# Top-k attention with two mixture layers on one core: deeper attention pipeline in a new order, and expert tiles of 128 tokens

### What does this kernel compute?

```python
scores = scale * np.matmul(q, k.transpose(0, 1, 3, 2))
kth = np.partition(scores, -top_k, axis=-1)[..., -top_k:-top_k + 1]
mask = scores >= kth
...
return np.matmul(attn, v).astype(np.float32)

# routed layer: N, D, E, F = (2304, 512, 8, 1024)
do_compute = skip_score > 0
...
xc = x[do_compute]
logits = xc @ w_gate
e_idx = np.argmax(logits, axis=1)
...
h = np.maximum(xc[mask] @ w1[e], 0.0)
y[mask] = gate_w[mask, None] * (h @ w2[e])
...
out[do_compute] = xc + y

# gated layer: 512 -> 1536 -> 512
g = x @ w_gate
silu = g * (1.0 / (1.0 + np.exp(-g)))
val = x @ w_val
return (silu * val @ w_out).astype(np.float32)
```

### Which lines change?

The scores get six buffers in place of three, and the exponents three in place of two; the last key chunk of the exponents is padded from 64 to 128 columns with zeros, so that all five chunks are transposed alike and copied by one instruction. The output of the product with V leaves the bank of the scores for the second bank of the transposes, and it runs over the 65 columns that are kept (130 in the middle tile). In a window TensorE takes the next scores first, then the transposes, then the work filled in, then the product; the last transpose waits until the output of the tile before is copied. ScalarE takes the exponent and the copy of the output ahead of the copy of the transposed probabilities. Expert tiles hold 128 tokens, and there are at most 16 in place of 20.

```diff
@@ -33,13 +33,14 @@
 HFC = FC // 2
 WP = 3
 WC = FC // WP
-XS = 96
+XS = 128
 XT = TOK // XS
-MT = XT + NE
+MT = (TOK + NE * (XS - 1)) // XS
 SLOTS = MT * XS
 TB = 3
 NB = TOK // TB
 QW = S + P
+SB = 6
 NEG = -3.0e38
 SCALE = float(D) ** -0.5
 
@@ -91,10 +92,10 @@
             w2c = sb("w2c", [P, EC, DM], F32, r)
         qk = [sb(f"qk{i}", [P, QW + S]) for i in range(2)]
         vb = [sb(f"vb{i}", [P, KC, 2, D + 1]) for i in range(2)]
-        sc = [sb(f"sc{i}", [P, S]) for i in range(3)]
-        ex = [sb(f"ex{i}", [P, S]) for i in range(2)]
+        sc = [sb(f"sc{i}", [P, S]) for i in range(SB)]
+        ex = [sb(f"ex{i}", [P, KC * P]) for i in range(3)]
         wk = [sb(f"wk{i}", [P, S]) for i in range(2)]
-        m8 = [sb(f"m8{i}", [P, TOPK]) for i in range(3)]
+        m8 = [sb(f"m8{i}", [P, TOPK]) for i in range(SB)]
         ngm = [sb(f"ngm{i}", [P, 1]) for i in range(2)]
         pT = [sb(f"pT{i}", [P, KC, P]) for i in range(2)]
         xu = sb("xu", [P, NT, H, D + 1])
...
@@ -148,9 +148,9 @@
                 wr = [sb(f"wr{i}", [P, 2, DC, P], F32, r2) for i in range(2)]
                 wh = [sb(f"wh{i}", [P, 2, DC, P], F32R, r2) for i in range(2)]
                 wl = [sb(f"wl{i}", [P, 2, DC, P], F32R, r2) for i in range(2)]
+                with ExitStack() as r3:
+                    yg = [sb(f"yg{i}", [P, DM], F32, r3) for i in range(2)]
                 th = [sb(f"th{i}", [P, NB], F32, r2) for i in range(2)]
-                us = [sb(f"us{i}", [P, NB], F32, r2) for i in range(2)]
-                yg = [sb(f"yg{i}", [P, DM], F32, r2) for i in range(2)]
             with ExitStack() as r2:
                 woh = sb("woh", [P, FC, DM], F32R, r2)
                 wol = sb("wol", [P, FC, DM], F32R, r2)
@@ -160,9 +160,10 @@
 
 
         psS = ctx.enter_context(nc.psum_tensor("psS", [P, 2, 512], F32))
-        psT = ctx.enter_context(nc.psum_tensor("psT", [P, 512], F32))
-        psU = ctx.enter_context(nc.psum_tensor("psU", [P, 512], F32))
-        psO = psS[:, 1, 512 - 2 * (D + 1):512]
+        psTU = ctx.enter_context(nc.psum_tensor("psTU", [P, 2, 512], F32))
+        psT = psTU[:, 0, :]
+        psTf = psTU[:, :, :].rearrange("p b f -> p (b f)")
+        psO = psTU[:, 1, 256:256 + 2 * (D + 1)]
         pA = ctx.enter_context(nc.psum_tensor("pA", [P, 512], F32))
         pB = ctx.enter_context(nc.psum_tensor("pB", [P, 512], F32))
         pC = ctx.enter_context(nc.psum_tensor("pC", [P, 512], F32))
@@ -175,6 +176,7 @@
         pool_seat = sem("pool_seat")
         sp_seat = sem("sp_seat")
         zero_ok = sem("zero_ok")
+        pads_zeroed = sem("pads_zeroed")
         scratch_zeroed = sem("scratch_zeroed")
         head_in = [sem(f"head_in{i}") for i in range(2)]
         scores_ready = sem("scores_ready")
@@ -382,14 +384,17 @@
             pool.dma_start(ys[0:SLOTS, :].rearrange("(p r) d -> p r d", p=P), zeros).then_inc(scratch_zeroed, 16)
             pool.dma_start(ys[SLOTS:SLOTS + 1, :], zeros[0:1, 0, :]).then_inc(scratch_zeroed, 16)
 
+            for i in range(3):
+                nc.gpsimd.memset(ex[i][:, S:KC * P], 0.0).then_inc(pads_zeroed, 1)
+
             def mask(n, p):
 
                 pool.wait_ge(exp_ready, n + 1)
                 pool.wait_ge(kth_ready, n + 1)
                 settled(pool, pool_seat)
-                nc.gpsimd.tensor_scalar(sc[p % 3][:, :], sc[p % 3][:, :], m8[p % 3][:, TOPK - 1:TOPK], None, ALU.is_ge).then_inc(mask_ready, 1)
+                nc.gpsimd.tensor_scalar(sc[p % SB][:, :], sc[p % SB][:, :], m8[p % SB][:, TOPK - 1:TOPK], None, ALU.is_ge).then_inc(mask_ready, 1)
                 pool.wait_ge(mask_ready, n + 1)
-                nc.gpsimd.tensor_tensor(ex[p % 2][:, :], sc[p % 3][:, :], ex[p % 2][:, :], ALU.mult).then_inc(probs_ready, 1)
+                nc.gpsimd.tensor_tensor(ex[p % 3][:, 0:S], sc[p % SB][:, :], ex[p % 3][:, 0:S], ALU.mult).then_inc(probs_ready, 1)
 
             def scatter(q):
 
@@ -476,20 +481,19 @@
         def _(act):
             def copy_scores(n, p):
                 act.wait_ge(scores_ready, n + 1)
-                wait(act, probs_ready, n - 2)
-                nc.scalar.activation(sc[p % 3][:, :].rearrange("p (a b) -> p a b", a=2), psS[:, :, 0:S // 2], ACT.Copy).then_inc(scores_copied, 1)
+                wait(act, probs_ready, n - SB + 1)
+                nc.scalar.activation(sc[p % SB][:, :].rearrange("p (a b) -> p a b", a=2), psS[:, :, 0:S // 2], ACT.Copy).then_inc(scores_copied, 1)
 
             def exponent(n, p):
                 act.wait_ge(rowmax_ready, n + 1)
-                nc.scalar.mul(ngm[p % 2][:, :], m8[p % 3][:, 0:1], -SCALE).then_inc(negmax_ready, 1)
-                wait(act, probsT_ready, n - 1)
+                nc.scalar.mul(ngm[p % 2][:, :], m8[p % SB][:, 0:1], -SCALE).then_inc(negmax_ready, 1)
+                wait(act, probsT_ready, n - 2)
                 act.wait_ge(negmax_ready, n + 1)
-                nc.scalar.activation(ex[p % 2][:, :], sc[p % 3][:, :], ACT.Exp, bias=ngm[p % 2][:, :], scale=SCALE).then_inc(exp_ready, 1)
+                nc.scalar.activation(ex[p % 3][:, 0:S], sc[p % SB][:, :], ACT.Exp, bias=ngm[p % 2][:, :], scale=SCALE).then_inc(exp_ready, 1)
 
             def copy_probsT(n, p):
                 act.wait_ge(probsT_ready, n + 1)
-                nc.scalar.activation(pT[p % 2][:, 0:KC - 1, :], psT[:, :].rearrange("p (c q) -> p c q", q=P), ACT.Copy)
-                nc.scalar.activation(pT[p % 2][0:KL, KC - 1, :], psU[0:KL, 0:P], ACT.Copy).then_inc(probsT_copied, 1)
+                nc.scalar.activation(pT[p % 2][:, :, :].rearrange("p c q -> p (c q)"), psTf[:, 0:KC * P], ACT.Copy).then_inc(probsT_copied, 1)
 
             def copy_out(n, h, t):
                 act.wait_ge(out_ready, n + 1)
@@ -500,15 +504,18 @@
                     o = int(t > MID) * (D + 1)
                     nc.scalar.activation(xu[:, t, ds(h, 1), :], psO[:, o:o + D + 1].unsqueeze(1), ACT.Copy).then_inc(out_copied, 1)
 
-            def body(b, h0, last, fill):
+            def body(b, h0, first, last, fill):
                 for p in WINDOWS:
                     if not (last and p + 1 >= BODY):
                         copy_scores(b + (p + 1), p + 1)
-                    copy_probsT(b + (p - 2), p - 2)
                     if not (last and p >= BODY):
                         exponent(b + p, p)
-                    copy_out(b + (p - 2), h0 + (p - 2) // NT, (p - 2) % NT)
+                    if not (first and p == 2):
+                        copy_out(b + (p - 3), h0 + (p - 3) // NT, (p - 3) % NT)
+                    copy_probsT(b + (p - 2), p - 2)
                     fill(p - 2)
+                if last:
+                    copy_out(b + (BODY - 1), h0 + 1, NT - 1)
 
             def router_tiles(q, ts):
                 for t in ts:
@@ -596,9 +603,10 @@
             exponent(0, 0)
             copy_scores(2, 2)
             exponent(1, 1)
-            with act.Fori(0, ITS - 1) as it:
-                body(it * BODY, it * 2, False, lambda w: None)
-            body((ITS - 1) * BODY, (ITS - 1) * 2, True, lambda w: None)
+            body(0, 0, True, False, lambda w: None)
+            with act.Fori(1, ITS - 1) as it:
+                body(it * BODY, it * 2, False, False, lambda w: None)
+            body((ITS - 1) * BODY, (ITS - 1) * 2, False, True, lambda w: None)
 
 
             q, b = sems[0], H * NT
@@ -647,10 +655,10 @@
 
             act.wait_ge(q["xn_ready"], NT)
             for it in range(2):
-                body(b + it * BODY, 2 * it, False, experts_beside(it))
+                body(b + it * BODY, 2 * it, it == 0, False, experts_beside(it))
             late_experts(q)
             for i in range(2):
-                body(b + (2 + i) * BODY, 2 * (2 + i), i == 1, gated_beside(i))
+                body(b + (2 + i) * BODY, 2 * (2 + i), False, i == 1, gated_beside(i))
             for u in range(BESIDE - U0, BESIDE):
                 tanh_and_split(u)
 
...
@@ -850,13 +858,13 @@
             def gate_unit(q, fc, par, tb):
                 n, b = TB * fc + tb, (par * TB + tb) % 2
                 dve.wait_ge(q["tanh_ready"], n + 1)
-                nc.vector.scalar_tensor_tensor(out=us[b][:, :], in0=th[b][:, :], scalar=1.0, in1=(pA, pC)[b][:, 0:NB], op0=ALU.add, op1=ALU.mult).then_inc(q["g_used"], 1)
+                nc.vector.scalar_tensor_tensor(out=th[b][:, :], in0=th[b][:, :], scalar=1.0, in1=(pA, pC)[b][:, 0:NB], op0=ALU.add, op1=ALU.mult).then_inc(q["g_used"], 1)
 
             def value_unit(q, fc, par, tb):
                 n, b = TB * fc + tb, (par * TB + tb) % 2
                 dve.wait_ge(q["g_used"], n + 1)
                 dve.wait_ge(q["v_ready"], n + 1)
-                nc.vector.scalar_tensor_tensor(out=a32[:, ds(fc, 1), tb * NB:(tb + 1) * NB], in0=us[b][:, :].unsqueeze(1), scalar=0.5,
+                nc.vector.scalar_tensor_tensor(out=a32[:, ds(fc, 1), tb * NB:(tb + 1) * NB], in0=th[b][:, :].unsqueeze(1), scalar=0.5,
```

(34 more changed lines are left out.)

### What does the profiler show before the change?

The page is one execution under the profiler, slowest core; times in us unless marked ns, Lnnn a source line. Parts: engine busy times, 40 slices in busy tenths (PEclk is TensorE's granted clock), DMA queues, the critical chain, the costliest instruction groups (busy, mean ns, idle before and its releaser), DMA issues.

```text
span 1549.8 us, 20493 instructions
## 1 busy us (share of the span) xinstructions
PE 1389.5 (90%) x6864; PEld 1100.8 (71%) x6864; DVE 855.7 (55%) x1704; ACT 504.8 (33%) x1143; POOL 622.3 (40%) x392
## 2 busy tenths in 40 slices
PE   6898889998869999999689999989969993999899
PEld 3666666666657667666478888888857752999887
DVE  8988988889556766763787777534100003222310
ACT  3444444444313334332343443332211111211222
POOL 5654655556234444442664554422430003121133
PEclk9766766667557999999889999997989995999999
DMA  6000000000007455450310100120159945111000
GB/s 261 27 1 26 26 26 10 16 26 26 26 28 265 145 200 182 143 202 7 118 42 28 53 28 15 31 80 15 48 193 317 323 143 184 41 41 41 0 27 34
DMA packets 72056, 133.42 MB, mean 86 GB/s; under 512 B 4183, under 2 KB 28887, under 8 KB 71712
## 3 DMA queue, kind: packets, MB, share of 16 engines
q1 hardware_dynamic: 66864, 114.33, 21.7%
q0 software_dynamic: 3200, 14.67, 2.5%
q10 hardware_dynamic: 1904, 3.34, 0.6%
HBM read 114.32 MB, written 20.65 MB: 87 GB/s over the span
## 4 chain that ended last, share of the span: by engine, by line
PE 74%; issue 10%; DVE 5%; POOL 5%; DMA 2%; ACT 2%; DVEq 0%; ACTq 0%; SPq 0%; POOLq 0%
PE psS L957 13%; PE psS L941 10%; PE pC L1025 8%; PE psT L949 5%; PE pB L1015 4%; PE pA L1015 4%; DVE m L731 2%; DVE wk L740 2%; PE pA L1077 2%; PE pA L1078 2%; PE pC L986 2%; POOL sc L390 2%; PE pA L1079 2%; PE pA L1063 2%; PE pA L1065 2%
## 5 line engine op out<-in xcount | busy, mean ns | idle before, releaser
L390 POOL TENSOR_SCALAR sc<-sc,m 128x576 f32<-128x576 f32 x144 | 249.0, 1729 | 378.7 <-DVE m L731 370.3
L731 DVE MAX8 m<-wk 128x8 f32<-128x576 f32 x432 | 310.2, 745 | 0.7
L957 PEld LDWEIGHTS psS<-vb,pT 128*128 128x128 f32 (+1 forms) x1440 | 230.5, 232 | 98.4 <-PE psS L941 41.6
L957 PE MATMUL psS<-vb,pT 128*128 128x130 f32 (+1 forms) x1440 | 281.4, 343 | 7.1 <-ACT pT L492 3.4
L941 PE MATMUL psS<-qk 64*128 64x288 f32 (+1 forms) x576 | 226.1, 524 | 21.0 <-ACT sc L480 12.2
L740 DVE MATCH_REPLACE8 wk<-m,wk 128x576 f32<-128x576 f32 x288 | 213.8, 742 | 0.0
L392 POOL TENSOR_TENSOR ex<-sc,ex 128x576 f32<-128x576 f32 x144 | 202.8, 1408 | 12.0
L731 DVE MAX8 m<-sc 128x8 f32<-128x576 f32 x144 | 108.8, 756 | 153.4 <-ACT sc L480 149.3
L941 PEld LDWEIGHTS psS<-qk 64*128 64x128 f32 (+1 forms) x576 | 119.8, 230 | 87.4 <-ACT sc L480 32.5
L949 PE MATMUL psT<-cs,ex 128*128 128x128 f32 x576 | 117.0, 337 | 63.5 <-POOL ex L392 63.1
L501 ACT ACTIVATE xu<-psS 128x65 f32<-128x65 f32 (+1 forms) x128 | 28.8, 225 | 396.9 <-PE psS L957 396.9
(11 more groups left out here) (145 smaller groups left out, 2260.0 us busy)
## 6 DMA issues: line engine op xcount, KB each, us to landing
w1b<-in_w SPq DMA_DIRECT2D x13, 2048.0 KB, 8.2
w2b<-in_w SPq DMA_DIRECT2D x13, 2048.0 KB, 9.4
w1c<-in_w SPq DMA_DIRECT2D x4, 2048.0 KB, 8.6
w2c<-in_w SPq DMA_DIRECT2D x4, 2048.0 KB, 9.9
wr<-in_wg SPq DMA_DIRECT2D x24, 256.0 KB, 3.1
wr<-in_wv SPq DMA_DIRECT2D x24, 256.0 KB, 3.3
wor<-in_wo SPq DMA_DIRECT2D x6, 1024.0 KB, 9.8
qk<-in_qx SPq DMA_DIRECT2D x16, 352.0 KB, 3.4
```

The lines of the kernel that those rows point to most:

```text
L390: nc.gpsimd.tensor_scalar(sc[p % 3][:, :], sc[p % 3][:, :], m8[p % 3][:, TOPK - 1:TOPK], None, ALU.is_ge).then_inc(mask_ready, 1)
L731: nc.vector.max(m8[p % 3][:, 8 * r:8 * r + 8], (wk[p % 2] if r else sc[p % 3])[:, :]).then_inc(done, 1)
L957: last = nc.tensor.matmul(psO[:, 0:2 * D + 2], pT[par][0:k, c, :], vb[hh][0:k, c, :, :].rearrange("p b d -> p (b d)"), start=c == 0, stop= ...
```

### How long did it take before?

| | before |
|---|---|
| median of 3 runs | 1546.07 us |
| lowest and highest | 1535.36 and 1555.13 us |
| span of the profiled execution | 1549.8 us |
| TensorE busy | 1389.5 us (90%) |
| VectorE busy | 855.7 us (55%) |
| GpSimd busy | 622.3 us (40%) |
| ScalarE busy | 504.8 us (33%) |
| granted TensorE clock, 60 to 345 us | 0.66 to 0.69 |
| granted TensorE clock, 500 to 700 us | 1.00 |

### What was expected?

VectorE and TensorE were taken to share the limit in the first half's attention, TensorE at full clock to be it in the second's. Sum: 1546 - 10 - 18 + 8 - 17 + 2, about 1510 us, range 1474 to 1548.

### What happened to the run time?

Change in run time: +1.1%.

| | before | after |
|---|---|---|
| median | 1543.76 us (4 runs) | 1563.59 us (4 runs) |
| lowest and highest | 1535.36 and 1555.13 us | 1555.06 and 1569.74 us |
| ratio after to before, 95% interval | | 1.0111, [1.0069, 1.0153] |
| profiled span | 1549.8 us | 1565.1 us |
| first half's attention ends (VectorE's reciprocal of the sums) | 411.1 us | 472.7 us |

The change costs 1.1% by the interval's ratio (the two medians alone give 1.3%). The change loses 61.6 us in the first half's attention and gains most of it back in the two stretches that follow: from the end of that attention to the first use of the gathered rows 337.9 us became 304.2, and from there to the end of the second half's attention 301.6 us became 285.6.

A forecast was written before the change was run, and what follows sets the result against it.

The forecast's parts named there:

- 10 us gained in the first half: First half's attention: buffer gain less TensorE's new wait for ScalarE's copy leaves 0.1 to 0.2 us a tile, 10 us.
- six score buffers: First half's attention: they remove the copies' wait for a score buffer, at most 0.62 us x 72 tiles, 45 us.
- a bare wait for ScalarE's copy: First half's attention: TensorE waits between transposes and product with V, which the scores used to cover; no separate size given.
- The products: Second half's attention: ten records at 65 columns take 1.2 to 1.3 us, not 1.51; 0.25 us x 72 tiles, 18 us less.
- The scores first in the second half's windows: Second half's attention: scores wait for a copy behind ScalarE's expert and gate work, 5 to 10 us back, summed as 8.
- the ninth expert tile: First half's experts: at 128 tokens the ninth tile, alone on TensorE from 721.43 to 738.38 us, goes; 17 us less.
- the wider expert tiles: Expert tiles: hidden products at 128 columns add at most 5 us over 16 tiles, summed as 2 us more.
- The strongest other side: First half: TensorE stays at low clock, over 7 us a tile; wider experts 1 us each; near 1565 us; no separate chance.

### Why was the prediction wrong?

The prediction was 1510 us with a range of 1474 to 1548; the kernel took 1563.59, 1.1% more than before by the ratio 1.0111 [1.0069, 1.0153].

**The main cause of the slowdown.** In the first half's attention the new order leaves TensorE idle for 0.79 us of every tile while ScalarE copies the transposed probabilities, and the output products move half the columns. The granted clock from 160 to 345 us fell from 0.68 to 0.55, about 90% of the time at 1.2 GHz. There TensorE's serial chain takes 6.66 us a tile, against 4.84 us of VectorE's work, and the first half's attention ended at 472.7 us in place of 411.1. At the old mix of levels the new loop would have kept the old pace (34.5 tiles in 185 us by estimate, 34.2 before); it made 29.9. Single edits of the changed kernel show that the clock is the cause. With products of 130 columns alone it took 1482.89 us at a clock of 0.78, though its tile at the lower level was longer (6.80 us); with three useless 128-column transposes put into the idle 0.79 us it took 1481.23 us at 0.75, and its chain at the lower level was still 6.66 us. So only the clock can have saved the 81 and 82 us. With the old order of TensorE alone it took 1480.91 us; there the clock (0.67) and the chain (5.61 us) both changed, so this edit does not tell them apart. The new order and the halved products cost the time together: either one undone gives it back. With three products of 8 columns in the idle time it took 1556.07 us at a clock of 0.55, so three extra operations there are not enough; which property of the added work counts stays open. The Trainium skill, TensorE: Matmul & The Clock Gate, section "What's actually happening", has the clock set by how busy the engine has been recently; the trace agrees that work in the idle time brings it back, but the rows with more busy time are not those with the higher clock (168.30 of 185 us at 0.55 with the small spares, 149.26 of 185 us at 0.78 with the wide products).

**The step that failed: 10 us gained in the first half.** The prediction saw both parts: six score buffers worth up to 45 us, and a bare wait for ScalarE's copy. It put their sum at 10 us gained; it was 61.6 us lost. What it missed is that the clock would not stay where it was: I took the mix of levels from before, 0.69, as given, and gave the lasting low clock only a tail (1565 us, which is where the time ended). The chain at the lower level, over 7 us in the forecast, was 6.66. The gain put down to the buffers, up to 45 us, was about right: with TensorE's old order put back the same attention ended at 377.6 us, 33.5 earlier than in the kernel before (411.1), with VectorE busy 181.18 of 185 us. The buffers were not tried apart from the rest of the change.

**The products: right sign, wrong reason, and 0.45 us in place of 0.25.** The prediction gave the halved columns 0.25 us a tile. Ten records went from 1.51 to 1.06 us at full clock. But with 130 columns in the changed kernel they took 1.12 us, so the width is worth 0.06 us a tile. The place in the order is worth about 0.19: in the kernel before the product stood right behind the scores, and where no scores stand ahead of it, at the end of that kernel's attention, it takes 1.31 us; with the new order alone, put into the kernel before, it takes 1.32. The 0.20 that remain, from 1.32 to 1.12, come from the padding of the last key chunk to 128 rows and the output in a bank of its own. Chain of waits of the kernel before, and of the kernel before with the new order:

```profile
997.65 1.31 PE psS L957 x10
```

```profile
1238.80 1.32 PE psS L957 x10
```

The 0.19 are in part only moved: after the scores TensorE's weight loads are idle, and in the changed kernel this idle time stands ahead of the transposes. Timeline after, 900 to 903 us, and before, 199 to 207 us:

```profile
902.30 0.53 PEld L958 LDWEIGHTS psTU<-cs,ex 128*128 128x128 f32 x5 [0.39 <-issue]
```

```profile
200.28 0.50 PEld L957 LDWEIGHTS psS<-vb,pT 64*128 64x128 f32 x2 [0.23 <-issue]
```

The Trainium skill, TensorEngine Tiling (Array Packing), section "Key Properties", says that a change of the tiling mode drains the engine; the row of before, and another at 206.51 us, have TensorE's weight loads idle for 0.23 us ahead of the 64-row loads of the last chunk, which fits. The padding was not tried apart from the bank, so the split of the 0.20 us stays open. And with the halved columns put back, which cost these 0.06 us a tile, the clock of the changed kernel came back.

**The scores first in the second half's windows: 8 us of loss forecast, a gain measured.** From the first gathered rows to the end of the attention it is 285.6 us with the new order and 296.3 with the old one put back, so there the new order helps by 10.7 us. From the end of the first half's attention to the end of the second's the change gains 49.7 us, where the terms of the prediction come to 25 (18 for the product and 17 for the ninth expert tile, less 8 for the waiting scores and 2 for the wider expert tiles). With the old order put back it is still 38.9 us (from 377.6 to 978.2 us it takes 600.6 where before had 639.5); in these are the ninth expert tile and what the shorter product is worth in 72 tiles.

**The ninth expert tile.** It went, as forecast. With tiles of 96 tokens in the changed kernel the time was 1575.27 us, so it is worth 11.7 us and not 17. The hidden products of 128 columns take 3.59 us and those of 96 took 3.57, each with 32 records of the same weights: the columns hardly count, as the prediction had it.

**The strongest other side** named the right place and nearly the right time (1565 us), the time in part by luck: it counted 1 us for each wider expert tile, which did not come, and it took the lower level as lasting without seeing what would hold the clock there. The order alone, put into the kernel before, took 1883.14 us with a tile of 8.26 us: the rest of the change is what kept the loss small.

### What carries over to other kernels?

Where TensorE's clock is below full in a stage, work out the chain of a tile at both levels, and ask whether the change takes columns away or opens an idle gap: narrower products that save 0.06 us a tile cost 81 us in this kernel, as the chain at 1.2 GHz (6.66 us) lay above the bound of VectorE (4.84 us) and at 2.4 GHz (3.98 us) below it. Put something between an operation whose result another engine must copy and the one that reads the copy, as the next scores did here. A part that is to be left out or padded should be timed in its own rows before a gain is put down to it.

### What did the runs show of the hardware that was not expected?

- Useless work of 128 columns in an idle gap took the time from 1563.59 to 1481.23 us; the same number of operations with 8 columns left it at 1556.07 (ratios to before 0.9589 and 1.0091; the changed kernel has 1.0111).
- The product with 65 columns takes 1.06 us for ten records at full clock and with 130 columns 1.12 us, with the same weight loads. With 130 columns and a last chunk of 64 rows it took 1.31 us, and 1.51 right behind the scores. The loads of 64-row weights took no less (184 ns against 190 in before's windows, 880 to 980 us); the Trainium skill, TensorE: Matmul & The Clock Gate, section "LDWEIGHTS (loading the stationary operand)", has the load's time follow its columns and not its rows, and the rows agree.
- The granted clock at the start of a trace can mislead: with the new order alone in the kernel before, the row of 60 to 160 us says 1.00, but the scores in it take 2.29 us for four records, their length at 1.2 GHz, as they do at 203.68 us. The length of a known operation is the safer reading.
